# Attention, a mixture of experts and a gated layer: rows and logits as one 144-column product, with three changes of order

## What was changed

- Rows and logits: `gates` now holds, beside its 16 columns, the 128 columns of the identity (copied there by GpSimd once). Four products of 144 columns replace the four transposes and four products of 16 columns. Each of the four leaves 128 row values and 16 partial logits in the two banks that the attention outputs use; VectorE adds the four partial logits with a reduction in `choose`, after ScalarE's copy of the rows. The outputs of the next unit wait for that sum.
- The turned k no longer waits for the row copy. The wait for the scaled k and the signal for turned k are split off those of q, and the state update comes ahead of the outputs in a step.
- ScalarE splits a weight piece before it copies the rows, and does the first unit's evacuations ahead of three small transfers.
- The last pieces of the first two experts' weights (`PRE_A` to `PRE`) are loaded only once the second leading tile is turned.
- TensorE reads the numbers of the first tile behind the leading ones within the last half of the tile before it.

```diff
--- before.py
+++ after.py
@@ -26,6 +26,7 @@
 KE = FE // P
 LEAD = 2
 LEAD_UNITS = 20
+WIDE = P + 2 * EXPERTS
 BLOCK = 32
 GROUPS = P // BLOCK
 TILES = (TOKENS - EXPERTS) // P + EXPERTS + LEAD
@@ -102,9 +103,9 @@
 def build(nc, q, k, v, w_gate, w_og, w1, w2, f_gate, f_val, f_out, rms_g, out):
     with ExitStack() as ctx:
         sem_names = """
-            scales_in consts_in rest_in gates_in rms_in mats_set
+            scales_in consts_in rest_in gates_in idents_set rms_in mats_set
             q_in0 q_in1 q_in2 k_in0 k_in1 k_in2 v_in0 v_in1 v_in2
-            q_scaled k_scaled qk_turned q_ready k_ready scores_done masked y_done x_out x_stored0 x_stored1
+            q_scaled k_scaled q_turned k_turned q_ready k_ready scores_done masked y_done x_out x_stored0 x_stored1
             state_done state_ready x_turned xT_out logits_done
             onehot_ready sums_done ranks_done slots_ready lead_step lead_ready bases_set
             route_step logits_out exps_done gates_ready index_ready control_ready
@@ -130,7 +131,6 @@
 
 
         con = sb(ctx, "con", [P, C_N])
-        gates = sb(ctx, "gates", [P, KD, 2 * EXPERTS])
         rms = sb(ctx, "rms", [P, KD])
         row_scale = sb(ctx, "row_scale", [P, UNITS])
         row_idx = sb(ctx, "row_idx", [P, TILES + 1], U32)
@@ -177,6 +177,7 @@
             probs = sb(over, "probs", [P, 2, HEADS, P])
             state = sb(over, "state", [P, 2, PAIRS, HD])
             xT = sb(over, "xT", [P, KD, P])
+            gates = sb(over, "gates", [P, KD, WIDE])
             con_a = sb(over, "con_a", [P, A_N])
             slot_idx = sb(over, "slot_idx", [P, UNITS], U32)
             onehot = sb(over, "onehot", [P, UNITS, EXPERTS], BF16)
@@ -326,11 +327,12 @@
         out_stored = [s[f"out_stored{t}"] for t in range(BLK)]
 
         Q_T, K_T, SC0, SC1, Y0, Y1, ST, LOG = range(8)
-        X_N = K_T
         UP0, UP1, HT0, HT1, DOWN, XG_T = Q_T, SC0, SC1, Y1, Y0, ST
         FREE = [K_T, LOG]
         GV = [[UP0, UP1], [HT0, XG_T]]
         SUM = [DOWN, HT1, K_T, LOG]
+
+        rows_and_logits = banks[:, :, :].rearrange("p r (j w) -> p (r j) w", j=2)[:, :, 0:WIDE]
 
         def state_sums():
             return bank[ST][:, 0:PAIRS * HD].rearrange("p (i d) -> p i d", d=HD)
@@ -447,6 +449,7 @@
 
             for u in range(UNITS):
                 step(u)
+            sp.wait_ge(s["tile_turned"], LEAD)
             for i in range(PRE_A, PRE):
                 load_pre(i)
 
@@ -492,17 +495,17 @@
             def turn_qk(u):
 
                 pe.wait_ge(s["q_scaled"], u + 1)
+                if u:
+                    pe.wait_ge(s["q_ready"], u)
+                for i in range(PAIRS):
+                    mm = pe.transpose(quad(Q_T)[:, i, :], q_s[:, u % 2, i * P:(i + 1) * P], ident)
+                mm.then_inc(s["q_turned"], 1)
                 pe.wait_ge(s["k_scaled"], u + 1)
                 if u:
-                    pe.wait_ge(s["q_ready"], u)
                     pe.wait_ge(s["k_ready"], u)
                 for i in range(PAIRS):
-                    pe.transpose(quad(Q_T)[:, i, :], q_s[:, u % 2, i * P:(i + 1) * P], ident)
-                if u > 1:
-                    pe.wait_ge(s["x_out"], u - 1)
-                for i in range(PAIRS):
                     mm = pe.transpose(quad(K_T)[:, i, :], k_s[:, u % 2, i * P:(i + 1) * P], ident)
-                mm.then_inc(s["qk_turned"], 1)
+                mm.then_inc(s["k_turned"], 1)
 
             def outputs(u):
 
@@ -510,7 +513,7 @@
                 pe.wait_ge(s["masked"], 2 * (u + 1))
                 pe.wait_ge(v_in[u % RAW], 16 * (u // RAW + 1))
                 if u:
-                    pe.wait_ge(s["xT_out"], u)
+                    pe.wait_ge(s["logits_done"], u)
                 if carried:
                     pe.wait_ge(s["state_ready"], with_state(u))
                     for a in range(2):
@@ -558,25 +561,15 @@
                                    start=(c == 0 and i == 0), stop=True, skip_group_check=True)
                 mm.then_inc(s["state_done"], 1)
 
-            def gate_logits(u):
+            def turn_x(u):
 
                 if u == 0:
                     pe.wait_ge(s["gates_in"], 64)
-                pe.wait_ge(s["xT_out"], u + 1)
-                if u:
-                    pe.wait_ge(s["onehot_ready"], u)
-                    pe.wait_ge(s["slots_ready"], u)
-                at = bank[LOG][:, u * 2 * EXPERTS:(u + 1) * 2 * EXPERTS]
-                for i in range(KD):
-                    mm = pe.matmul(at, xT[:, i, :], gates[:, i, :], start=(i == 0), stop=(i == KD - 1),
-                                   skip_group_check=True)
-                mm.then_inc(s["logits_done"], 1)
-
-            def turn_x(u):
-
+                    pe.wait_ge(s["idents_set"], 1)
                 pe.wait_ge(s["xT_out"], u + 1)
                 for i in range(KD):
-                    mm = pe.transpose(quad(X_N)[:, i, :], xT[:, i, :], ident)
+                    mm = pe.matmul(rows_and_logits[:, i, :], xT[:, i, :], gates[:, i, :], start=(i % 2 == 0), stop=True,
+                                   skip_group_check=True)
                 mm.then_inc(s["x_turned"], 1)
 
             def ranks(u):
@@ -595,9 +588,9 @@
 
             def step(u):
                 turn_qk(u)
+                state_sum(u)
                 if u:
                     outputs(u - 1)
-                state_sum(u)
                 if u == 2:
                     pe.wait_ge(s["mats_set"], 4)
                 if u > 1:
@@ -605,7 +598,6 @@
                 scores(u)
                 if u:
                     turn_x(u - 1)
-                    gate_logits(u - 1)
 
             pe.wait_ge(s["consts_in"], 16)
             for u in range(UNITS):
@@ -645,6 +637,7 @@
 
             def down_tile(a, at):
 
+                numbers = None
                 if not (isinstance(a, int) and a == 0):
                     pe.wait_ge(s["tile_out"], a)
                 for g in range(2):
@@ -652,6 +645,9 @@
                         if not g and x is hidh and wt is w2l:
                             turn_hidden(a, 1)
                             turn_rows(a + 1)
+                        if g and x is hidl and isinstance(a, int) and a == LEAD - 1:
+                            pe.wait_ge(s["control_ready"], 1)
+                            numbers = tile_numbers(LEAD)
                         if wt is w2h:
                             pe.wait_ge(s["hTh" if x is hidh else "hTl"], 2 * a + g + 1)
                         for f in range(4 * g, 4 * g + 4):
@@ -659,10 +655,14 @@
                                            start=(f == 0 and x is hidh and wt is w2h),
                                            stop=(f == KE - 1 and x is hidl))
                 mm.then_inc(s["tiles_done"], 1)
-
-            def expert_tile(a):
-                at = pe.value_load(run_at[0:1, ds(a, 1)], min_val=0, max_val=HALF)
-                run = pe.value_load(run_of[0:1, ds(a, 1)], min_val=0, max_val=EXPERTS - 1)
+                return numbers
+
+            def tile_numbers(a):
+                return (pe.value_load(run_at[0:1, ds(a, 1)], min_val=0, max_val=HALF),
+                        pe.value_load(run_of[0:1, ds(a, 1)], min_val=0, max_val=EXPERTS - 1))
+
+            def expert_tile(a, numbers=None):
+                at, run = numbers or tile_numbers(a)
                 pe.wait_ge(s["tileT_lo"], a + 1)
                 pe.wait_ge(s["lo_done"], RUN * run + PER)
                 up(a, at, 0)
@@ -678,18 +678,16 @@
             pe.wait_ge(s["tileT_lo"], 1)
             pe.wait_ge(s["lo_done"], RUN)
             up(0, 0, 0)
-            gate_logits(last)
-            pe.wait_ge(s["x_out"], last)
             turn_x(last)
             up(0, 0, 1, lambda: turn_hidden(0, 0))
             ranks(last)
-            pe.wait_ge(s["xT_out"], UNITS)
+            pe.wait_ge(s["logits_done"], UNITS)
             down_tile(0, 0)
             for a in range(1, LEAD):
                 pe.wait_ge(s["tileT_lo"], a + 1)
                 up(a, 0, 0)
                 up(a, 0, 1, lambda: turn_hidden(a, 0))
-                down_tile(a, 0)
+                numbers = down_tile(a, 0)
             def turn_first(half):
 
                 for t in range(BLK):
@@ -701,8 +699,8 @@
                         if t == BLK - 1:
                             mm.then_inc(s["xn_turned"], 1)
 
-            pe.wait_ge(s["control_ready"], 1)
-            with pe.Fori(LEAD, SURE - 2) as a:
+            expert_tile(LEAD, numbers)
+            with pe.Fori(LEAD + 1, SURE - 2) as a:
                 expert_tile(a)
             runs = pe.value_load(flags[0:1, 0:1], min_val=0, max_val=EXPERTS - 2) + 2
             expert_tile(SURE - 2)
@@ -804,10 +802,11 @@
         def _(act):
             def evacuate_turned(u):
 
-                act.wait_ge(s["qk_turned"], u + 1)
+                act.wait_ge(s["q_turned"], u + 1)
                 if u > 1:
                     act.wait_ge(s["y_done"], u - 1)
```

(20 more changed lines are left out.)

## What the kernel has to compute

```python
# 1: attention with a decaying state, 4 batches, 8 heads, 768 steps, 64 dims
state = gamma * state + k[t] v[t]^T          # per head
y[t]  = (1 / sqrt(64)) * q[t] @ state
x = y.transpose(0, 2, 1, 3).reshape(3072, 512)
# 2: top-1 mixture of 8 experts, 512 -> 1024 -> 512
logits = x @ w_gate
e_idx  = argmax(logits)
gate_w = softmax(logits)[e_idx]
eom    = sigmoid(x @ w_output_gate)
out[rows of e] = gate_w * eom[e] * (relu(x[rows of e] @ w1[e]) @ w2[e])
# 3: gated layer, 512 -> 1536 -> 512
xn  = x / sqrt(mean(x^2) + 1e-6) * rms_g
res = (silu(xn @ w_gate) * (xn @ w_val)) @ w_out
```

## Baseline

| what | value |
|---|---|
| device time, median of 3 | 1096.33 us (1095.4 to 1097.17) |
| profiled execution, own time | 1097.85 us |
| profiled execution, span | 1096.3 us, 20423 instructions |
| TensorE busy | 1082.4 us, 99% of the span |
| VectorE, ScalarE, GpSimd busy | 450.0, 387.1, 182.3 us |
| attention | from the start to about 143 us |
| granted clock, mean | 0.998 |

### Its profile

The page is one execution under the profiler, slowest core; times in us unless marked ns, Lnnn a source line. Parts: engine busy times, 40 slices in busy tenths (PEclk is TensorE's granted clock), DMA queues, the critical chain, the costliest instruction groups (busy, mean ns, idle before and its releaser), DMA issues.

```text
span 1096.3 us, 20423 instructions
## 1 busy us (share of the span) xinstructions
PE 1082.4 (99%) x6291; PEld 902.5 (82%) x6292; DVE 450.0 (41%) x902; ACT 387.1 (35%) x619; POOL 182.3 (17%) x245
## 2 busy tenths in 40 slices
PE   7999999999999999999999999999999999999998
PEld 6998887888888888888888888888888888888887
DVE  4777766533424325433434232422333242333222
ACT  3555435443535446444232231313133131313112
POOL 2544413422221201000100300200030011001000
PEclk9999999999999999999999999999999999999999
DMA  9999815535445533423201210101020001101001
GB/s 209 266 251 264 239 49 201 159 107 137 115 125 157 191 122 117 156 95 125 77 1 39 78 34 5 55 22 38 0 77 17 21 38 39 38 0 39 1 1 39
DMA packets 114837, 102.58 MB, mean 94 GB/s; under 512 B 82112, under 2 KB 87648, under 8 KB 114784
## 3 DMA queue, kind: packets, MB, share of 16 engines
q1 hardware_dynamic: 99520, 67.12, 23.0%
q0 software_dynamic: 8832, 26.81, 7.9%
q10 hardware_dynamic: 6432, 7.96, 2.1%
HBM read 76.41 MB, written 20.22 MB: 88 GB/s over the span
## 4 chain that ended last, share of the span: by engine, by line
PE 97%; DMA 1%; issue 0%; ACT 0%; ACTq 0%; POOL 0%; DVE 0%; SPq 0%; POOLq 0%
PE bank L726 15%; PE bank L725 15%; PE bank L727 15%; PE banks L658 15%; PE bank L632 14%; PE banks L725 3%; PE banks L726 3%; PE banks L727 3%; PE bank L541 2%; PE banks L527 2%; PE bank L571 2%; PE bank L643 1%; PE bank L621 1%; PE bank L579 1%; PE banks L643 1%; PE banks L520 1%
## 5 line engine op out<-in xcount | busy, mean ns | idle before, releaser
L1419 DVE TENSOR_TENSOR gated<-bank,sig 128x512 f32<-128x512 f32 (+1 forms) x78 | 50.7, 649 | 312.3 <-ACT sig L1032 308.5
L1032 ACT ACTIVATE sig<-bank 128x512 f32<-128x512 f32 x72 | 43.1, 598 | 319.9 <-PE bank L727 306.3
L725 PE MATMUL bank<-xh,w1h 128*128 128x512 f32 x384 | 149.4, 389 | 0.0
L726 PE MATMUL bank<-xl,w1h 128*128 128x512 f32 x384 | 149.4, 389 | 0.0
L727 PE MATMUL bank<-xh,w1l 128*128 128x512 f32 x384 | 149.4, 389 | 0.0
L1041 ACT ACTIVATE hh<-prod 128x512 fp32r<-128x512 f32 (+1 forms) x78 | 46.7, 599 | 110.6 <-DVE prod L1427 106.1
L725 PEld LDWEIGHTS bank<-xh,w1h 128*128 128x128 f32 x384 | 72.1, 188 | 15.0
L727 PEld LDWEIGHTS bank<-xh,w1l 128*128 128x128 f32 x384 | 72.1, 188 | 15.0
L726 PEld LDWEIGHTS bank<-xl,w1h 128*128 128x128 f32 x384 | 72.1, 188 | 14.9
L1632 POOL DMA_INDIRECT out_rows<-x_out,cur_idx x10 | 10.1, 1007 | 407.9 <-ACT x_out L1048 318.7
L1433 DVE TENSOR_TENSOR hl<-prod,hh 128x512 fp32r<-128x512 f32 (+1 forms) x78 | 50.8, 651 | 51.5 <-ACT hh L1041 49.3
(11 more groups left out here) (241 smaller groups left out, 2083.5 us busy)
## 6 DMA issues: line engine op xcount, KB each, us to landing
stage<-in_moe_w SPq DMA_DIRECT2D x64, 512.0 KB
expert_rows<-tile_o ACTq DMA_DIRECT2D x29, 256.0 KB
q_raw<-in_q SPq DMA_DIRECT2D x24, 256.0 KB
k_raw<-in_k SPq DMA_DIRECT2D x24, 256.0 KB
v_raw<-in_v SPq DMA_DIRECT2D x24, 256.0 KB
stage<-stage SPq DMA_DIRECT2D x80, 64.0 KB, 2.0
stage<-in_moe_w_out SPq DMA_DIRECT2D x6, 512.0 KB
stage<-in_moe_w_gate SPq DMA_DIRECT2D x5, 512.0 KB
```

What stands on the lines that cost most here:

```text
L725: pe.matmul(out_ap, lh, rh, start=first, stop=False, skip_group_check=True)
L726: pe.matmul(out_ap, lh, rl, start=False, stop=False, skip_group_check=True)
L1032: nc.scalar.activation(sig[:], bank[GV[f % 2][0]][:, :], ACT.Sigmoid).then_inc(s["sig_done"], 1)
L1419: v3.tensor_tensor(gated[:, part], bank[GV[f % 2][0]][:, part], sig[:, part], ALU.mult)\
```

## Expected

TensorE was taken as the bound through attention, with nothing behind limited by anything else. Savings of 3.6 + 2.8 + 1.2 + 1.1 = 8.7 us on 1096.3 gave 1087.6; 0.7 kept back for new waits made 1088.3 us, range 1084.5 to 1094.

## On the chip

The kernel needs nearly the same time, 0.23% less.

The changed kernel takes 1094.68 us (median of 12, 1093.74 to 1095.72), the kernel before, timed again beside it, 1096.99 us (median of 12, 1095.21 to 1100.88): a ratio of 0.9977, 95% interval 0.9968 to 0.9986. It is faster by 2.3 us by the medians and 2.5 by the ratio, where 8.0 us (1088.3 us) were forecast, and lies above the range.

The account below looks back on a forecast made before the run.

Parts of the forecast that it names:

- the 144-column product: In each attention unit on TensorE, eight records replace transposes and logits: 0.10 to 0.22 us less, 24 times, about 3.6 us.
- late weight pieces: Near the last row scatter, moving these loads to the leading tiles removes a 1.1 us TensorE idle and slow clock: 2.8 us.
- tile numbers read early: Behind the leading tiles, early reading saves 0.9 us of issue and about 0.3 us at a lower clock: 1.2 us.
- the first unit's q: At the start, q transposes run within TensorE's 7.4 us wait for the scaled k, not behind it: 1.1 us saved.
- The danger named: Outputs wait for VectorE's sum; TensorE stands 0.6 us in 22 units, 13 us, about 1101 us; slower by over 0.2%: 0.06.

## Review

### Why the prediction was wrong

**What decides the time.** 8.0 us less were forecast and 2.3 were measured. TensorE bounds the stage of attention, as forecast, and the 144-column product is a larger gain than forecast: with four transposes and products of 16 columns put back, a unit of the changed kernel takes 5.77 us and not 5.52, so the product is worth 0.25 us in each of 24 units, 6.0 us, where 3.6 were forecast. But the sum had no term for what comes with it. Because rows and partial logits now lie in the banks of the outputs, the state update was put ahead of the outputs to give the row copy and VectorE's sum time. That place costs 0.15 us in each unit that has a state update and a carried state: moved alone in the kernel before it raised the period from 5.62 to 5.77 us and the time by 0.45% (interval 0.31 to 0.59), 4.9 us. Over 15 units the period accounts for 2.3 us of that; the rest is not traced. In the five outputs that no state update precedes, TensorE still waits for the sum, 1.9 us. Together 4.2 of the 6.0 us are given back where they were earned, and 1.8 are left.

The other three savings were forecast at 5.1 us together: 2.8 for late weight pieces, 1.2 for tile numbers read early, 1.1 for the first unit's q. No run shows any of them as a gain of the kernel. So the small gain has two main causes, and two steps of the forecast failed above all: a product was priced by its own rows with the rest of the period taken as unchanged (4.2 us), and a gap that one profile showed was taken for a cost of every execution (2.8 us).

**Why the place costs.** The parts of a unit use different tile forms of the array. With the state update (128x64) ahead of the carried products (64x64) and those of v (128x64), one more change of form lies on the way. With the carried products put last, so that the two 128x64 parts adjoin, the same work took 2.09 us and not 2.24, the period 5.37 us and not 5.52, and the kernel 1091.41 us, 0.42% under the kernel before (interval 0.28 to 0.55), where the changed kernel is 0.23% under it. The Trainium skill, "TensorEngine Tiling (Array Packing)", section "Key Properties", states that "Changing tiling mode (not just tile) drains the TensorE". By that rule each added change of form costs time, and the traces agree; the one added change costs 0.15 us a unit here. That it is the form, and no other trait of the parts that adjoin, rests on these three orders and that rule; no run changed a form alone.

**The late weight pieces** were to save 2.8 us, the gap of 1.1 us at the row copy near 133 us and the stretch at a granted clock of 0.66 behind it. In the two profiles that stretch is indeed 2.85 us shorter. But this took one execution for all of them, and not a typical one: it took 1097.85 us, against medians of 1095.70 to 1096.99. With this part alone the kernel stayed within the noise (ratio 0.9994, interval 0.9983 to 1.0004). Two kernels whose pieces load as before, one with the tile numbers read early and one with the state update moved, carried 344 and 315 GB/s in the same 5 us, where the kernel before had 374, and had no gap and a clock of 1.00. In the profile of before the row copy (here ScalarE's line) stood 3.51 us for the scatter of earlier rows to land:

```profile
133.29 0.60 ACT L827 ACTIVATE x_out<-bank 128x512 f32<-128x512 f32 x1 [3.51 <-DMA x_rows<-x_out,slot_idx]
```

Waits of TensorE for the row copy come in some executions and at changing units: near 133 us in the profile of before, near 80 and 108 with the late pieces alone, near 108 and 125 with the product put back. Of the 35 executions of the kernel before that were timed beside the experiments, six had a mean granted clock below 1.000, as the profiled one had, and all six took 1097.85 us or more.

The first 12 runs of before reach from 1095.2 to 1100.9 us, those of the changed kernel only from 1093.7 to 1095.7. So part of the median's gain may be that such delays are missing; which part of the change takes them away is open. The turned k that no longer waits for the row copy is one candidate: the two other kernels that have this, the changed one with the state update put back and the one with the carried products last, also spread by only 2.0 and 1.6 us. But the kernel with the tile numbers alone, which keeps that wait, spread by 1.4 us, and neither this wait nor ScalarE's new order was tested by itself.

**The tile numbers** read early were to save 1.2 us, as nothing but TensorE was taken for a limit there. The 0.9 us of issue did go, but the second limit was right behind it: VectorE reaches the low part of the hidden rows of tile 2 (the first behind the two leading ones) 27.5 us after it begins to place the last unit's rows, in both kernels, behind the routing and four weight splits (4.6 us together). TensorE now waits there for 0.7 us. From the last ranks to tile 3 it is 32.28 us before and 32.32 after, and 32.27 with this part alone, so it is worth nothing here; the time with this part alone (ratio 0.9989, interval 0.9978 to 1.0001) includes no change. The last lines on VectorE before that point, of the kernel after:

```profile
168.97 4.62 DVE L1157 TENSOR_TENSOR w2l<-stage,w2h 128x1024 fp32r<-128x1024 f32 x4
173.51 0.68 DVE L1192 TENSOR_TENSOR hidl<-bank,hidh 128x512 fp32r<-128x512 f32 x1
```

In the kernel before, TensorE began the product that needs this part at 178.44 us, when VectorE had finished at 178.34 (177.66 + 0.68): there was no wait to see, but no room either.

```profile
177.66 0.68 DVE L1187 TENSOR_TENSOR hidl<-bank,hidh 128x512 fp32r<-128x512 f32 x1
178.44 1.15 PE L658 MATMUL banks<-w2h,hidl 128*128 x4
```

**The first unit's q ahead of k** was to save 1.1 us. The first unit's scores do start earlier in each of the four traced kernels that have this part, at 9.38 to 9.84 us against 10.59 to 11.51 in the four that do not. But by the third unit's scores nothing steady is left: 20.51 to 21.01 us with it, 20.45 to 21.87 without. In the changed kernel (20.63 against 20.45 before) the third unit's state update stands 1.3 us for its v. With the order put back there is no such wait, but one of 0.46 us for VectorE's sum. And in these kernels the first matmuls run longer than later ones: the first unit's scores take 1.32 us to the next start in the kernel before, 1.81 in the changed one and 2.01 with the order put back, where 1.09 is usual later, so an earlier start is given back in part. The granted clock reads 1.00 there in all three; why they run longer was not isolated.

**The danger named** was that the outputs wait for VectorE's sum in every unit, 1101 us. The mechanism was right and bounded by the order: with the state update put back behind the outputs such waits grow from 1.9 us in 5 places to 7.0 us in 23, and the kernel took 1098.46 us (ratio to before 1.0027 against 0.9977, 0.5% slower than the changed one). To let VectorE sum while ScalarE copies was not tried, as both would read the same PSUM bank at once; the Trainium skill, "PSUM — Partial Sum Buffer", section "PSUM bank collisions raise a hardware error", counts two reads among the collisions. No run here shows that.

### What to carry to other kernels

Price a change by the period of the whole unit, from one point to the same point of the next: what is moved to make room for a cheaper product has its own price, and one more change of tile form on TensorE cost 0.15 us a unit here, so adjoin the parts of one form. A gap seen in one profile is no saving until other executions show it; look first whether the profiled execution was a slow one of its kernel, and compare the gap with the spread of the times. And where a wait is to be removed, look how close behind it the next engine stands: a chain that ends 0.1 us before its reader takes the whole gain.

### What was not expected of the hardware

- A change of tile form costs TensorE time that appears as neither idle nor a wait. The 128x64 state update takes 0.52 us to the next start before tiles of its form, 0.57 before 128x128 tiles (96.30 to 96.87) and 0.62 before 64x64 tiles. The products of v, also 128x64, take 0.92 before their own form (95.38 to 96.30), 0.97 before 64x64 tiles (92.81 to 93.78) and 1.02 before 128x128 tiles (89.17 to 90.19). A single change thus shows as 0.05 to 0.10 us on the part ahead of it; the 0.15 us of a unit is the sum of two such differences.
- Eight float32 records of 144 columns take 1.09 us, 0.136 each; eight of 16 columns take 0.81, 0.10 each. Nine times the columns cost about a third more, so it is the number of records that costs. The four transposes alone were four records (0.49 us), and the joined product has eight: the logits within it cost 0.60 us, against 0.81 by themselves.
- A row copy waited 3.51 us for a scatter's landing in an execution with 374 GB/s over 5 us; in executions of two other kernels with 344 and 315 GB/s in the same 5 us TensorE did not wait for it.
